# Attention, top-32 mask and two feed-forward layers on one core: first pair ranked in a staggered order from PSUM, and engine orders changed in the steps that turn no x tile

## The edit

- The load of the first q goes out from ACT's queue and no longer ahead of the loads of k on SP's.
- DVE sets 128 columns of `work` to zero; PE multiplies these zeros six times before the first scores.
- For pair 0 DVE reads the first head's scores from PSUM instead of from ACT's copy, in an order of its own; ACT copies the second head first, and the first head only after DVE's first replace (`FIRST_RANK`).
- Steps without a turn of x: PE computes the remaining scores ahead before `down` and the second `turn`, and makes the second `turn` before `turn_g`. Steps with one keep PE's order (`turn_step`); in these ACT makes the second relu before `evict_output`. In both kinds ACT makes `hi_of_w_out` before the exponentials and no longer at the end of the step.
- POOL's orders in both kinds of step are those of before wherever both apply: `lo_of_x` occurs in turning steps alone, `normalise` in others alone.
- Chunks 4 and 5 of `w_in` are split one step earlier. `down` comes as two halves, each waiting for its own chunk of `wout_lo`; a tile's first `down` waits for `acc_out` in the raw steps too.

```diff
-W_IN_AT = {-1: [0], 0: [1], 1: [2], 2: [3], 3: [4], 4: [5], 5: [6], 6: [7]}
+W_IN_AT = {-1: [0], 0: [1], 1: [2], 2: [3, 4], 3: [5], 4: [], 5: [6], 6: [7]}
...
+        FIRST_RANK = {at: n + 1 for n, at in enumerate((
+            "max 0 0", "put 0 0", "max 1 0", "max 0 1", "put 1 0", "put 0 1", "max 1 1", "max 0 2",
+            "put 1 1", "put 0 2", "max 1 2", "put 1 2"))}
...
-            sp.dma_start(q_sb[:, 0, :], qT[0]).then_inc(q0_in, 16)
...
             def copy_first(c):
                 at = SC[1 - c] + c * S
                 if c == 0:
-                    act.wait_ge(half_scored, 1)
+                    act.wait_ge(rank_step, FIRST_RANK["put 0 0"])
...
+            nc.scalar.dma_start(q_sb[:, 0, :], qT[0]).then_inc(q0_in, 16)
+            for c in (1, 0):
                 copy_first(c)
...
-            for i in range(FIRST_STEP, N_PAIRS):
+            first_scores = flat[:, SC[1]:SC[1] + S]
+
+            def first_largest(c, r):
+                if r:
+                    dve.wait_ge(rank_step, FIRST_RANK[f"put {c} {r - 1}"])
+                elif c:
+                    dve.wait_ge(copied, 1)
+                else:
+                    dve.wait_ge(half_scored, 1)
+                largest = nc.vector.max(top32[:, 0, c, 8 * r:8 * r + 8],
+                                        work[:, c, :] if r else s_sb[:, 0, c, :] if c else first_scores)
...
+            def first_replace(c, r):
+                dve.wait_ge(rank_step, FIRST_RANK[f"max {c} {r}"])
+                nc.vector.match_replace(work[:, c, :], top32[:, 0, c, 8 * r:8 * r + 8],
+                                        work[:, c, :] if r else s_sb[:, 0, c, :] if c else first_scores,
+                                        -3.0e38).then_inc(rank_step, 1)
+
+            nc.vector.memset(work[:, 0, 0:P], 0.0).then_inc(warm_set, 1)
+            first_largest(0, 0)
+            first_replace(0, 0)
+            first_largest(1, 0)
+            first_largest(0, 1)
+            first_replace(1, 0)
+            first_replace(0, 1)
+            first_largest(1, 1)
+            first_largest(0, 2)
+            first_replace(1, 1)
+            first_replace(0, 2)
+            first_largest(1, 2)
+            first_largest(0, 3)
+            first_replace(1, 2)
+            first_largest(1, 3)
+            for i in range(FIRST_STEP + 1, N_PAIRS):
                 rank(pair(i + 2), pair(i))
...
             def step(i):
                 output, finished = pair(i), pair(i - 1)
...
                     turn_x(x_turn(i))
+                for n in ahead_now[1:]:
+                    score(pair(PARKED[n]))
                 if going_down(i) is not None:
-                    down(going_down(i))
+                    down_half(going_down(i), 0)
+                if going_down(i) is not None:
+                    down_half(going_down(i), 1)
+                if output is not None:
+                    turn(output, 1)
+                if turning(i) is not None:
+                    turn_g(turning(i))
+                if going_up(i) is not None:
+                    up(going_up(i))
...
+            pe.wait_ge(warm_set, 1)
+            for n in range(6):
+                nc.tensor.matmul(ps[:, T, 0:P], work[:, 0, 0:P], work[:, 0, 0:P], start=True, stop=True)
             pe.wait_ge(ident_step, 2)
             score(pair(0))
             for i in range(FIRST_STEP, LAST_STEP + 1):
-                step(i)
+                if x_turn(i) is None:
+                    step(i)
+                else:
+                    turn_step(i)
```

More of the change, by code:

```diff
@@ L160, in attention_ffn @@
         copied = sem("copied")
+        warm_set = sem("warm_set")
         ahead = sem("ahead")
@@ L499, in step, with turn_step @@
                     mask(chain, 0)
+                if finished is not None and finished.hp == PAIRS - 1:
+                    normalise(finished)
+                if chain is not None:
+                    mask(chain, 1)
+                if x_turn(i) is not None:
+                    lo_of_x(x_turn(i))
+                for c in W_IN_AT.get(i - 1, []):
+                    lo_of_w_in(c)
+                for c in W_OUT_AT.get(i - 1, []):
+                    lo_of_w_out(c)
+                if turning(i) is not None and turning(i) >= RAW:
+                    lo_of_g(turning(i))
+            def turn_step(i):
+                chain, output, finished = pair(i + 1), pair(i), pair(i - 1)
+                if chain is not None:
+                    bound(chain)
+                if output is not None and output.hp == PAIRS - 1:
+                    denominator(output)
+                if turning(i) is not None:
+                    slope_and_sum(turning(i))
+                if chain is not None:
+                    mask(chain, 0)
                 if x_turn(i) is not None:
@@ L648, in step @@
                     relu(chain, 1)
+                for c in W_OUT_AT.get(i, []):
+                    hi_of_w_out(c)
                 if score is not None:
@@ L666, in step, with turn_step @@
                     hi_of_w_in(c)
+            def turn_step(i):
+                score, chain, output, finished = direct(i), pair(i + 1), pair(i), pair(i - 1)
+                ahead_now = AHEAD.get(i, [])
+                if turning(i) is not None:
+                    halves_of_h(turning(i))
+                if output is not None:
+                    evict_turned(output, 0)
+                if chain is not None:
+                    relu(chain, 0)
+                if x_turn(i) is not None:
+                    evict_x_turn(x_turn(i))
+                if chain is not None:
+                    relu(chain, 1)
+                if finished is not None and finished.hp % 2:
+                    evict_output(finished)
+                if score is not None:
+                    copy_scores(score)
+                for n in ahead_now[:1]:
+                    keep_scores(n)
                 for c in W_OUT_AT.get(i, []):
                     hi_of_w_out(c)
-            for c in range(2):
+                if chain is not None:
+                    exp(chain, 0)
+                if y_evict(i) is not None:
+                    evict_y(y_evict(i))
+                if turning(i) is not None:
+                    parts_of_g(turning(i))
+                if output is not None:
+                    evict_turned(output, 1)
+                if chain is not None:
+                    exp(chain, 1)
+                for n in ahead_now[1:]:
+                    keep_scores(n)
+                for c in W_IN_AT.get(i, []):
+                    hi_of_w_in(c)
+            nc.scalar.dma_start(q_sb[:, 0, :], qT[0]).then_inc(q0_in, 16)
+            for c in (1, 0):
                 copy_first(c)
             for i in range(FIRST_STEP, LAST_STEP + 1):
-                step(i)
+                if x_turn(i) is None:
+                    step(i)
+                else:
+                    turn_step(i)
             def hi_of_w2(c):
@@ L750, in rank @@
                         nc.vector.reciprocal(rden[:, output.j, :], den[:, output.j, :]).then_inc(rden_done, 1)
-            for i in range(FIRST_STEP, N_PAIRS):
+            first_scores = flat[:, SC[1]:SC[1] + S]
[4 more added lines that the diff above has]
+                    dve.wait_ge(copied, 1)
+                else:
+                    dve.wait_ge(half_scored, 1)
+                largest = nc.vector.max(top32[:, 0, c, 8 * r:8 * r + 8],
+                                        work[:, c, :] if r else s_sb[:, 0, c, :] if c else first_scores)
+                if 8 * r + 8 < TOPK:
+                    largest.then_inc(rank_step, 1)
+                else:
+                    largest.then_inc(ranked, 1)
+            def first_replace(c, r):
[19 more added lines that the diff above has]
+            for i in range(FIRST_STEP + 1, N_PAIRS):
                 rank(pair(i + 2), pair(i))
@@ L931, in turn_g, with down_half @@
                 done.then_inc(gt_full, 1)
-            def down(seq):
+            def down_half(seq, half):
                 tile, q = divmod(seq, QUADS)
@@ L938, in down @@
                     pe.wait_ge(wout_in[q], 16)
-                    if q == 0:
+                    if seq == 0:
                         pe.wait_ge(kept, KEPT)
@@ L942, in down @@
                     pe.wait_ge(glo_done, seq + 1 - RAW)
[L943 to L947, removed]
+                    if seq < RAW + QUADS:
+                        pe.wait_ge(olo_done, 2 * q + half + 1)
+                if q == 0 and tile:
+                    pe.wait_ge(acc_out, tile)
+                for n in (2 * half, 2 * half + 1):
                     f = QUADS * q + n
+                    first, last = f == 0, f == FC1 - 1
                     if seq < RAW:
-                        done = nc.tensor.matmul(ps[:, ACC, :], gT[:, n, :], wout_raw[:, f, :],
-                                                start=(f == 0), stop=(f == FC1 - 1))
```

(41 more changed lines are left out.)

## What the kernel has to compute

```python
scores = scale * np.matmul(q, k.transpose(0, 1, 3, 2))       # 2 x 8 heads, 576 x 576, D = 64
kth = np.partition(scores, -32, axis=-1)[..., -32:-31]        # 32nd largest of each row
scores = np.where(scores >= kth, scores, -1000000000.0)
attn = np.exp(scores - np.max(scores, axis=-1, keepdims=True))
attn = attn / (np.sum(attn, axis=-1, keepdims=True) + 1e-09)
x = np.matmul(attn, v)                                        # then (1152, 512)
h = x @ w_in                                                  # 512 -> 2048
x = (np.maximum(h, 0.0) + alpha * np.minimum(h, 0.0)) @ w_out # 2048 -> 512
return ((x @ w_a) * (x @ w_b)) @ w_o                          # 512 -> 1536 -> 512
```

## Baseline

| what | before |
|---|---|
| median of 3 runs | 649.62 us |
| the profiled execution, its own time | 648.23 us |
| its span in the trace | 646.4 us |
| PE busy | 609.6 us (94%) |
| DVE busy | 424.0 us (66%) |
| ACT busy | 350.8 us (54%) |
| POOL busy | 286.6 us (44%) |
| chain that ended last, by engine | PE 59%, DVE 28%, POOL 7%, issue 3%, ACT 2% |

### Profiler output for the unedited kernel

How to read it: one execution, slowest core, us unless ns; L and a number is a source line. 1 busy time by engine, 2 the same in 40 slices (tenths; PEclk the granted TensorE clock), 3 DMA queues, 4 the chain that set the end, 5 groups by cost and what they waited for, 6 DMA issues and landing times.

```text
span 646.4 us, 10854 instructions
## 1 busy us (share of the span) xinstructions
PE 609.6 (94%) x4176; PEld 505.0 (78%) x4176; DVE 424.0 (66%) x847; ACT 350.8 (54%) x630; POOL 286.6 (44%) x281
## 2 busy tenths in 40 slices
PE   6687799999998999999998999999999999999998
PEld 5455576666766788878776878899999999999997
DVE  5999999999999899999999106564221122212121
ACT  4889786677867777777776643453222112121112
POOL 0446687759999897788868660000000000000000
PEclk9888799999999999999999999999999999999999
DMA  8998951352203432233341352730011000010001
GB/s 276 388 367 313 311 189 38 98 156 65 79 22 100 141 94 82 58 85 123 115 117 36 111 171 81 272 120 1 1 50 50 0 1 1 0 50 1 1 1 49
DMA packets 30930, 68.06 MB, mean 105 GB/s; under 512 B 2720, under 2 KB 7328, under 8 KB 30752
## 3 DMA queue, kind: packets, MB, share of 16 engines
q1 hardware_dynamic: 30880, 67.38, 31.2%
HBM read 53.22 MB, written 14.16 MB: 104 GB/s over the span
## 4 chain that ended last, share of the span: by engine, by line
PE 59%; DVE 28%; POOL 7%; issue 3%; ACT 2%; DMA 0%; SPq 0%; ACTq 0%; POOLq 0%
DVE top L737 14%; DVE work L745 13%; PE ps L1023 8%; PE ps L1021 8%; PE ps L1022 8%; PE ps L950 4%; PE ps L1035 4%; PE ps L1036 4%; PE ps L1034 4%; PE ps L914 3%; PE ps L916 3%; PE ps L915 3%; PE ps L884 2%; PE ps L849 2%; PE ps L863 2%
## 5 line engine op out<-in xcount | busy, mean ns | idle before, releaser
L737 DVE MAX8 top<-work 128x8 f32<-128x576 f32 x216 | 151.7, 742 | 0.0
L797 DVE TENSOR_TENSOR ab<-ps,a_sb 128x384 f32<-128x384 f32 x36 | 20.1, 558 | 134.3 <-PE ps L1023 134.3
L745 DVE MATCH_REPLACE8 work<-top,work 128x576 f32<-128x576 f32 x144 | 105.6, 740 | 0.0
L458 POOL TENSOR_TENSOR p_sb<-s_sb,p_sb 128x576 f32<-128x576 f32 x72 | 101.9, 1427 | 6.0 <-ACT p_sb L565 6.0
L1021 PE MATMUL ps<-y_parts,wab 128*128 128x384 f32 x288 | 97.2, 338 | 0.0
L1023 PE MATMUL ps<-y_parts,wab 128*128 128x384 f32 x288 | 96.6, 336 | 0.0
L1022 PE MATMUL ps<-y_parts,wab 128*128 128x384 f32 x288 | 96.4, 335 | 0.0
L571 ACT ACTIVATE p_sb<-p_sb,neg_max 128x576 f32<-128x576 f32 x72 | 56.2, 780 | 49.7 <-POOL p_sb L458 49.7
L914 PE MATMUL ps<-win_hi,xT_parts 128*128 128x512 f32 x144 | 60.2, 418 | 6.7 <-POOL xT_parts L475 4.6
L565 ACT ACTIVATE p_sb<-s_sb,kth_big 128x576 f32<-128x576 f32 x72 | 55.1, 784 | 18.4 <-POOL neg_max L453 18.4
L706 ACT ACTIVATE ab_hi<-ab 128x384 fp32r<-128x384 f32 x36 | 18.9, 525 | 78.0 <-DVE ab L797 78.0
(11 more groups left out here) (96 smaller groups left out, 1352.9 us busy)
## 6 DMA issues: line engine op xcount, KB each, us to landing
v_sb<-in_v SPq DMA_DIRECT2D x36, 320.0 KB, 2.9
s_dram<-keep_sb SPq DMA_DIRECT2D x16, 576.0 KB, 4.5
s_sb<-s_dram SPq DMA_DIRECT2D x16, 576.0 KB, 3.9
k_sb<-in_kT SPq DMA_DIRECT2D x23, 288.0 KB, 4.0
win_raw<-in_w_in SPq DMA_DIRECT2D x4, 1024.0 KB, 8.6
wout_raw<-in_w_out SPq DMA_DIRECT2D x4, 1024.0 KB, 6.3
wab_raw<-in_w_a SPq DMA_DIRECT2D x8, 384.0 KB, 4.1
wab_raw<-in_w_b SPq DMA_DIRECT2D x8, 384.0 KB, 5.8
```

The costliest lines, as they stand in the source:

```text
L458: nc.gpsimd.tensor_tensor(p_sb[:, chain.par, c, :], s_sb[:, chain.slot, c, :], p_sb[:, chain.par, c, :], ALU.subtract).then_inc(masked, 1)
L737: largest = nc.vector.max(top32[:, pair.par, c, 8 * r:8 * r + 8], work[:, c, :] if r else s_sb[:, pair.slot, c, :])
L745: nc.vector.match_replace(work[:, c, :], top32[:, pair.par, c, 8 * r:8 * r + 8], work[:, c, :] if r else s_sb[:, pair.slot, c, :], -3.0e38)\
```

## Measured

Run time went down by 0.55%.

The change makes the kernel faster by about half a per cent. In the first comparison its median is 645.51 us (644.96 to 647.06, 5 runs) against 649.6 us before (5 runs), a ratio of 0.9945 with a 95% interval of 0.9927 to 0.9962 (the median of before in the text ahead of the prediction, 649.62 us, is that of three of these five). A second comparison of the same two kernels, made later among the experiments, gives 645.25 us against 648.45 us, ratio 0.9958 (0.9943 to 0.9972).

A forecast was written before the change was run, and what follows sets the result against it. DVE was taken to bound the first 347 us, the rest hanging on its last ranks. Gains of 2.1 us at the start and 0.3 us later, from 649.62 us, gave 647.2 us, range 644.5 to 650.2.

The forecast's parts named there:

- What bounds the kernel: Whole kernel: DVE bounds the first 347 us, ranking without a gap from 8.2 us but for 1.88 us; PE's rest follows.
- The front: Start of the kernel, up to the first ranks: an earlier load and first MAX8 and a filled gap gain 2.1 us.
- the gap of 0.40 us ahead of the second MAX8: DVE's wait between the first two MAX8 of the kernel: the replace fills it, gaining 0.40 us.
- the start of the scores: First scores on PE: k's load goes out 0.45 us earlier; products of zeros may quicken the eight passes, counted at 0.6 us.
- VectorE's spare time in the middle: Near 216 us DVE already waits 1.88 us for POOL's denominator; a merely earlier DVE would wait longer there.
- the middle: Stretch from DVE's ranks at 65 us to its pause near 216 us: should shift too, with 0.3 us counted on top.
- TensorE's order and the half waits: PE's steps: the second turn ahead of turn_g and half waits in down take off some tenths, counted at 0.3 us.
- The two splits of w_out ahead of the exponentials: ACT's steps: a cost of 1.04 us each, counted among what could lengthen the stretch before 216 us by 3 us.
- the case for a slower kernel: A held second turn and w_out splits add 3 us before DVE's wait near 216 us: 650.8 us; slower had chance 0.16.
- The hold of the second turn by the last score ahead: PE, steps 0 to 4: that score, waiting for ACT's copy at 69.00 us, can hold the second turn by up to 2 us.

## Looking back

### Why the prediction was right, and where it was not

The main cause of the measured gain is that VectorE, which ranks almost without a gap until 347 us and sets the end, waits less in two places. It begins pair 1 at 15.86 us and no longer at 17.21 us, and its pause for a denominator near 216 us is 0.50 us and no longer 1.88 us. Together that is 2.73 us, the whole difference of the traced spans (646.4 and 643.7 us). The pause shrank because ScalarE's splits of w_out no longer stand in front of the halves of h, for which GpSimd had halted by 0.56 and 0.85 us in a stretch where it was the engine without slack: with the splits moved alone the pause fell to 0.45 us and the kernel took 646.93 us against 648.37 us, and with them put back in the changed kernel the pause was 2.04 us and the time 647.55 us.

- **What bounds the kernel.** The prediction took VectorE as the bound of the first 347 us and everything behind as following its last ranks. That held: from its last reciprocal to the end it is 280.6 us in both traces, and from pair 1 to the denominator, without the pause, 198.7 us in both.
- **The front, forecast at 2.1 us (an earlier load, no copy ahead of the first MAX8, no gap ahead of the second, and 0.6 us from the products of zeros).** The mechanism was right for an earlier first MAX8, and the size was too large. Pair 1 began at 17.21, 16.71 and 16.74 us in three executions with the old front, and at 15.86, 16.16, 16.16 and 15.54 us in four with the new one: on the mean 16.89 - 15.93 = 1.0 us, and 1.35 us between the two profiles compared. Two terms were mis-sized. The first is the gap of 0.40 us ahead of the second MAX8: it was a matter of the execution, and two of the three with the old front had none. There the new order was even the slower one: from the first MAX8 to pair 1 it took 9.93 or 9.94 us in all four with the new front, against 9.65 and 9.66 us with the old front and no gap. The second is the start of the scores: the products of zeros hold TensorE until 3.98 us while the loads land at 3.42 us (measured without the products), so of the 0.66 us by which the load is earlier 0.5 us is given back. The first MAX8 came 1.07 us earlier on the mean, where the load, the copy and the products of zeros were counted at 0.45 + 0.65 + 0.6 = 1.7 us.
- **The shift arrives in spite of VectorE's spare time in the middle.** Right in the traces compared: with the front alone the pause stayed at 1.77 us, and the kernel took 647.18 us against 648.37 us. GpSimd waited for a rank of VectorE near 152 us, and its stretch without slack moved with that. It was not bound to come so: in one execution of the changed kernel without the products of zeros TensorE was behind, GpSimd had no wait for VectorE there, and the pause was 1.14 us and not 0.50 us.
- **TensorE's order and the half waits, forecast to gain 0.3 us.** Wrong: they brought nothing. With these orders and without the new front and the moved splits, the kernel took 648.99 us against 648.45 us, ratio 1.0007 (0.9997 to 1.0017), and the pause was 2.11 us.
- **The two splits of w_out ahead of the exponentials, counted only as a cost of 1.04 us each, in the case for a slower kernel.** This is the step that failed, with its sign turned. They delay exponentials, but the chain there did not run through ScalarE's exponentials; it ran from the split through the halves of h, which open the next step, to GpSimd. The price was read from ScalarE's row, and the question whom the splits kept waiting where they stood was not asked. The rows were in the trace before: GpSimd's halts of 0.56 and 0.85 us before `neg`, released by ScalarE. The term was worth 1.38 us.
- **The hold of the second turn by the last score ahead, feared at up to 2 us.** It came and cost nothing in the time. TensorE's weight loads of the second turn in step 3 began at 65.92 us before and at 69.00 us after, behind the score that starts at 67.62 us; the engine behind it lost only this, in ScalarE's timeline of the changed kernel:

```profile
69.81 0.71 ACT L611 ACTIVATE pT<-ps 128x640 f32<-128x640 f32 x1 [0.52 <-PE ps L974]
```

  That is 0.52 us of ScalarE's idle time, in a stretch where VectorE went on ranking without a pause. The slow case as a whole, 650.8 us, does not follow from its own terms either: a front of 2.1 us and a middle longer by 3 us make 649.62 - 2.1 + 3 = 650.5 us.
- **The time.** 647.2 us was forecast and 645.51 us measured. That the sum came so near, 2.4 us forecast and 2.73 us in the traces, is luck: half of it, 1.38 us, came from a move that the forecast had as a cost. The front was 0.75 us too large and the middle 1.08 us too small (1.38 us for 0.3 us), which leaves 0.3 us of the 1.7 us. The rest, 1.4 us, lies in the level of before: 649.62 us was the median of three runs, and the traced execution took 648.23 us; over 35 and 18 later runs the median of before was 648.37 and 648.45 us. Seen from there the gain is 2.7 to 3.2 us.

### What to carry to other kernels

Before a piece of work is moved within an engine's order, ask both ways: whom it will delay in the new place, and whom it delays where it stands now. The bracket behind the other engines' rows names the second. Look for the stretch in which some engine has hardly any idle time (here GpSimd between 152 and 214 us, for eight extra operations of 2.4 us). Halts of half a microsecond and more in there counted in full, if what a waiting engine needs is made behind them. The halts of the same kind at 114.87 and 124.44 us, 0.50 and 0.42 us long, were each followed by waits of 2 us and more for VectorE, which took them up.

An engine that paces a long stretch without a gap hands on what it gains at its start, provided that what it later waits for starts from it too. A pause in it is a warning and no verdict: the run with the front alone decided it, and the one execution with a pause of 1.14 us shows that another engine, there TensorE, can stand close behind.

### What the hardware showed that was not expected

The granted clock does not show how slow TensorE is at the start. In the changed kernel the granted clock from 4 to 8 us reads 1.00, the higher level of 2.4 GHz, and yet weight loads of the first scores took 334 ns in the median, where all 128 of this shape and pair of tiles in that execution have a median of 186 ns (ns: smallest, median, largest):

```profile
L955 PEld LDWEIGHTS ps<-k_sb,q_sb x8: 188/334/335, 3.9 to 5.6; 64*128 64x128 f32 x8
```

In a second execution of the same kernel the median was 284 ns, and the first MAX8 came at 5.60 us instead of 5.93 us. So the share of slow passes behind the same twelve passes of zeros (the six products ahead of the first scores) varies from one execution to the next. The Trainium skill, "TensorE: Matmul & The Clock Gate", section "What's actually happening", says of the start that the same kernel shows different counts of slow matmuls from run to run. These two executions agree, with 334 and 284 ns for the same eight loads.

The clock can also dip late. In the profiled execution of the changed kernel without the products of zeros (648.28 us, at the top of its runs, median 645.86 us) the granted clock of one stretch was 0.70. The windows view of that execution (columns: stretch and its length, then busy time of PE, PEld, DVE, ACT and POOL with counts, granted clock, DMA share, GB/s), and behind it the same stretch of the changed kernel:

```profile
350.00:355.00 5.00, 3.51 (x12) 2.72 (x11) 5.00 (x13) 3.30 (x7) 4.48 (x4) 0.70 0.00 0
```

```profile
350.00:355.00 5.00, 4.18 (x44) 3.50 (x46) 4.54 (x9) 3.93 (x10) 3.62 (x5) 1.00 0.00 0
```

In the dip, from 352 to 355 us, the granted clock was 0.50, the lower level of 1.2 GHz, and TensorE's passes of 512 columns took 0.63 us each and 0.39 us after it. TensorE had stood idle for 1.49 us just before, and for the same 1.49 us in the changed kernel, where the clock stayed at 1.00. DVE's next wait was 10.10 us there and 8.57 us here. 1.5 us is as much as one half of this change: read as an effect of the products of zeros, it would have been wrong by the whole of it. That no other execution of this kernel has the dip is not shown, since only one was traced.
